# One core: weights loaded one batch later during attention, a 64-row transpose of the left tile's q, the slot maximum compared by VectorE, k copied in two steps

### What does this kernel compute?

```python
k_p = k.reshape(B, H, Sp, 8, D).mean(axis=3)      # B = H = 8, S = 576, Sp = 72, D = 64
v_p = v.reshape(B, H, Sp, 8, D).mean(axis=3)
scores = (q @ k_p.T) / sqrt(D)
x = softmax(scores) @ v_p                          # reshaped to x: 4608 x 512
logits = x @ phi                                   # 32 slots
d = softmax over the 4608 tokens (logits);  slot_input = d.T @ x
for e in range(8):                                 # w1: 512 x 1024, w2: 1024 x 512
    slot_out[e] = relu(slot_input[e] @ w1[e]) @ w2[e]
x = softmax over the slots (logits) @ slot_out
h = x @ w_in                                       # 512 x 1024
solu = h * softmax(h)
out = (layer_norm(solu) * g_ln) @ w_out            # 1024 x 512
```

### What was edited?

Weights: batch 1 loads none, batches 2 to 5 load one half each, batch 6 loads two. The left tile's q is transposed with 128 rows for the first pair of heads only and with 64 rows for the other three. TensorE no longer puts the old `slot_max` beside the transposed maxima; VectorE takes the maximum of the new ones into a tile of its own and compares it with the old one in a second instruction. ScalarE copies the first half of the next batch's k in step 1 and the second in step 2 (both in step 2 before). In the last stage GpSimd stages the next tile ahead of `lo_col`, and in output tile 1 TensorE does two chunks of the output ahead of the next `h_t`. Two semaphores of the final division are one.

```diff
@@ -138,6 +138,7 @@
         ssum = [bump(f"ssum{i}", [P, H]) for i in range(2)]
         srec = [bump(f"srec{i}", [P, H]) for i in range(2)]
         lmax = bump("lmax", [P, SLOTS])
+        lmax_new = bump("lmax_new", [P, 1])
         alpha = [bump(f"alpha{i}", [P, 1]) for i in range(2)]
         dlog = bump("dlog", [P, TILES, SLOTS])
         dexp = bump("dexp", [P, TILES, SLOTS])
...
@@ -430,7 +431,10 @@
                 load_v(b + 1)
                 sp.wait_ge(sem("qT_ps"), b * TILES)
                 load_q(b + 1, 1 - b % 2)
-                load_w((b - 1) // 2, (b - 1) % 2)
+                if b >= 2:
+                    load_w((b - 2) // 2, b % 2)
+                if b == 6:
+                    load_w(2, 1)
                 if b < 6:
                     sp.wait_ge(sem("k_pooled"), b + 2)
                     load_k(b + 2)
...
@@ -612,11 +616,11 @@
             factor(1, 1)
 
             def out_step(i, k, base):
-                if not (isinstance(i, int) and (i + 1 < LEAD or i + 1 >= OUT_TILES)):
-                    lo_col(i + 1, k + 1)
                 if not (isinstance(i, int) and i + 1 >= OUT_TILES):
                     for j, n in made(i + 1, k + 1):
                         stage(j, n)
+                if not (isinstance(i, int) and (i + 1 < LEAD or i + 1 >= OUT_TILES)):
+                    lo_col(i + 1, k + 1)
                 for j, n in made(i, k):
                     factor(j, n)
 
...
@@ -634,23 +638,22 @@
                 act.wait_ge(sem("qT_ps"), num(tile) + 1)
                 copy(qT[bit(tile)][:, :, 0:n], b_qT[:, :].rearrange("p (j n) -> p j n", j=PAIRS)[:, :, 0:n]).then_inc(sem("qT_sb"), 1)
 
-            def both_halves(name, b, out, scale):
-
+            def one_half(name, b, out, scale, hh):
 
                 act.wait_ge(sem(f"{name}_ps"), b + 1)
+                for g, a, n in ((0, 0, 2), (0, 1, 2), (2, 0, 1)):
+                    o, i = fold_piece(out(hh), hh, g, a, n)
+                    last = copy(o, i, scale)
+                if hh:
+                    last.then_inc(sem(f"{name}_sb"), 1)
+
+            def kT_evac(b, par, hh):
+
+                one_half("kT", b, lambda hh: kblk_half(par, hh), 1.0 / POOL / D ** 0.5, hh)
+
+            def vT_evac(b):
                 for hh in range(2):
-                    for g, a, n in ((0, 0, 2), (0, 1, 2), (2, 0, 1)):
-                        o, i = fold_piece(out(hh), hh, g, a, n)
-                        last = copy(o, i, scale)
-                last.then_inc(sem(f"{name}_sb"), 1)
-
-            def kT_evac(b, par):
-
-
-                both_halves("kT", b, lambda hh: kblk_half(par, hh), 1.0 / POOL / D ** 0.5)
-
-            def vT_evac(b):
-                both_halves("vT", b, lambda hh: vpad[hh * D:(hh + 1) * D, :, 1 + hh * HEAD:1 + hh * HEAD + SP], 1.0 / POOL)
+                    one_half("vT", b, lambda hh: vpad[hh * D:(hh + 1) * D, :, 1 + hh * HEAD:1 + hh * HEAD + SP], 1.0 / POOL, hh)
 
             def vT_close(b):
 
...
@@ -741,8 +744,10 @@
                     dat_evac(b - 1)
                 if t == 3:
                     v72_evac(b, par)
+                if t == (2 if first else 1) and not last:
+                    kT_evac(b + 1, 1 - par, 0)
                 if t == 2 and not last:
-                    kT_evac(b + 1, 1 - par)
+                    kT_evac(b + 1, 1 - par, 1)
                 if t == 4 and not last and not first:
                     vT_evac(b + 1)
                 if first:
...
@@ -994,7 +999,9 @@
             def new_max(b, par):
 
                 dve.wait_ge(sem("lmaxT_ps"), b + 1)
-                dve.tensor_reduce(slot_max[par][:, :], b_tail[:, 0:P + 1], AX.X, ALU.max).then_inc(sem("m_ready"), 1)
+                dve.tensor_reduce(lmax_new[:, :], b_tail[:, 0:P], AX.X, ALU.max).then_inc(sem("lmax_new"), 1)
+                dve.wait_ge(sem("lmax_new"), b + 1)
+                dve.tensor_tensor(slot_max[par][:, :], lmax_new[:, :], slot_max[1 - par][:, :], ALU.max).then_inc(sem("m_ready"), 1)
 
             def d_sub(b):
                 dve.wait_ge(sem("mb_ps"), b + 1)
...
@@ -1284,8 +1291,9 @@
                 if not early:
                     pe.wait_ge(sem("qT_sb"), g)
                 for j in range(PAIRS):
-                    i = ql[par][:, j * P:(j + 1) * P] if t == 4 else qb[par][:, t, j * P:(j + 1) * P]
-                    last = pe.transpose(b_qT[:, j * P:(j + 1) * P], i, ident[:, :])
+                    m = P if j == 0 else n
+                    i = ql[par][0:m, j * P:(j + 1) * P] if t == 4 else qb[par][:, t, j * P:(j + 1) * P]
+                    last = pe.transpose(b_qT[:, j * P:j * P + m], i, ident[0:m, 0:m])
                 last.then_inc(sem("qT_ps"), 1)
 
             def scores(tile, early=False):
...
@@ -1387,10 +1395,7 @@
                 if not (isinstance(b, int) and b == 0):
                     pe.wait_ge(sem("slot_acc"), b)
                 for j in range(PAIRS):
-                    pe.matmul(b_tail[32 * j:32 * (j + 1), 0:P], lmax[:, :], ident[:, :], start=True, stop=True, tile_position=(0, 32 * j))
-                for j in range(PAIRS):
-                    last = pe.matmul(b_tail[32 * j:32 * (j + 1), P:P + 1], ident[0:SLOTS, 0:SLOTS], slot_max[1 - par][0:SLOTS, :], start=True, stop=True,
-                                     tile_position=(0, 32 * j))
+                    last = pe.matmul(b_tail[32 * j:32 * (j + 1), 0:P], lmax[:, :], ident[:, :], start=True, stop=True, tile_position=(0, 32 * j))
                 last.then_inc(sem("lmaxT_ps"), 1)
 
             def mb_t(b, par):
...
@@ -1715,8 +1720,11 @@
                     last_out_t(i)
                     return
                 if isinstance(i, int) and i < 3:
+                    ahead_of_h = 2 if i == 1 else 0
+                    if ahead_of_h:
+                        out_t(i, i, range(0, ahead_of_h))
                     h_t(2 * i + 2, 2 * i + 2)
-                    out_t(i, i, range(0, FC // 2))
+                    out_t(i, i, range(ahead_of_h, FC // 2))
                     h_t(2 * i + 3, 2 * i + 3)
                     uT_t(i + 1)
                     out_t(i, i, range(FC // 2, FC))
```

More of the change, by code:

```diff
@@ L1069, in _ @@
             dve.wait_ge(sem("den_acc"), B)
[L1070 to L1073, removed]
+            dve.tensor_scalar(accd1[:, :], acc_den[:, :], TINY, None, ALU.add).then_inc(sem("acc_rec"), 1)
+            dve.wait_ge(sem("acc_rec"), 1)
+            dve.reciprocal(accr[:, :], accd1[:, :]).then_inc(sem("acc_rec"), 1)
+            dve.wait_ge(sem("acc_rec"), 2)
             dve.tensor_scalar(acc_slot[:, :], acc_slot[:, :], alpha[1][:, :], accr[:, :], ALU.mult, ALU.mult).then_inc(sem("slot_acc"), 1)
```

### What does the profiler show before the change?

The page is one execution under the profiler, slowest core; times in us unless marked ns, Lnnn a source line. Parts: engine busy times, 40 slices in busy tenths (PEclk is TensorE's granted clock), DMA queues, the critical chain, the costliest instruction groups (busy, mean ns, idle before and its releaser), DMA issues.

```text
span 457.1 us, 10140 instructions
## 1 busy us (share of the span) xinstructions
PE 438.7 (96%) x3541; PEld 340.7 (75%) x3541; DVE 319.4 (70%) x543; ACT 264.6 (58%) x586; POOL 257.0 (56%) x349
## 2 busy tenths in 40 slices
PE   7699999999999999999989999999999999999997
PEld 6576877778787776444567888888888888888876
DVE  5787696877778783745579997777777777777311
ACT  2587867677776763315268756555655556666210
POOL 3669698787888331102014436666666666666540
PEclk9999999999999999999999999999999999999999
DMA  8979999998979558999800076666666666666642
GB/s 256 285 190 243 390 250 313 325 262 318 329 216 300 189 216 298 342 379 396 313 1 23 25 144 139 134 137 138 138 137 134 135 117 143 129 129 133 149 83 46
DMA packets 125743, 91.71 MB, mean 201 GB/s; under 512 B 104968, under 2 KB 105232, under 8 KB 123792
## 3 DMA queue, kind: packets, MB, share of 16 engines
q1 hardware_dynamic: 120544, 82.08, 65.6%
q10 hardware_dynamic: 5168, 9.24, 6.0%
HBM read 66.13 MB, written 9.44 MB: 165 GB/s over the span
## 4 chain that ended last, share of the span: by engine, by line
PE 72%; DVE 9%; DMA 6%; SPq 5%; ACT 4%; issue 2%; POOL 2%; DVEq 0%; ACTq 0%
PE banks L1688 12%; PE banks L1690 12%; PE banks L1689 12%; PE banks L1300 6%; DMA wslot<-in_moe_w 5%; PE banks L1357 4%; PE banks L1660 3%; PE banks L1409 3%; PE banks L1288 3%; PE banks L1373 3%; SPq L480 2%; PE banks L1550 2%; DVE smax L947 2%; PE banks L1572 2%; PE banks L1381 2%
## 5 line engine op out<-in xcount | busy, mean ns | idle before, releaser
L1688 PE MATMUL banks<-wo_hi,uh 128*128 128x512 f32 x280 | 109.6, 392 | 0.5 <-POOL ul L601 0.4
L1690 PE MATMUL banks<-wo_hi,ul 128*128 128x512 f32 x280 | 109.0, 389 | 0.0
L1689 PE MATMUL banks<-wo_lo,uh 128*128 128x512 f32 x280 | 108.9, 389 | 0.0
L601 POOL TENSOR_TENSOR ul<-u_col,uh 128x1024 fp32r<-128x1024 f32 x30 | 72.1, 2404 | 21.9 <-ACT uh L630 21.9
L524 POOL TENSOR_TENSOR attn<-attn,srec 128x576 f32<-128x576 f32 (+1 forms) x40 | 45.9, 1149 | 33.4 <-DVE srec L963 33.3
L868 ACT ACTIVATE sq<-u,st 128x1024 f32<-128x1024 f32 x36 | 41.5, 1152 | 39.9 <-DVE u L1183 39.9
L1688 PEld LDWEIGHTS banks<-wo_hi,uh 128*128 128x128 f32 x280 | 52.6, 188 | 12.0 <-issue 0.8
L1690 PEld LDWEIGHTS banks<-wo_hi,ul 128*128 128x128 f32 x280 | 52.6, 188 | 11.0
L1689 PEld LDWEIGHTS banks<-wo_lo,uh 128*128 128x128 f32 x280 | 52.6, 188 | 10.7
L1183 DVE SCALAR_TENSOR_TENSOR u<-banks,ex 128x1024 f32<-128x1024 f32 x35 | 42.7, 1223 | 22.0 <-ACT ex L859 21.9
L1173 DVE TENSOR_REDUCE st<-banks 128x1 f32<-128x1024 f32 x35 | 42.7, 1219 | 17.8 <-PE banks L1660 17.7
(11 more groups left out here) (193 smaller groups left out, 782.6 us busy)
## 6 DMA issues: line engine op xcount, KB each, us to landing
wslot<-in_moe_w SPq DMA_DIRECT2D x13, 2048.0 KB, 9.8
u_col<-u_blk SPq DMA_DIRECT2D x240, 64.0 KB, 2.2
qb<-in_q SPq DMA_DIRECT2D x32, 256.0 KB, 6.7
out<-osb ACTq DMA_DIRECT2D x32, 256.0 KB, 2.5
vraw<-in_v SPq DMA_DIRECT2D x8, 640.0 KB, 5.9
kraw<-in_k SPq DMA_DIRECT2D x7, 640.0 KB, 9.8
vraw<-in_v SPq DMA_DIRECT2D x8, 512.0 KB, 4.1
kraw<-in_k SPq DMA_DIRECT2D x7, 512.0 KB, 8.6
```

The source lines that it names most:

```text
L601: pool.tensor_tensor(ul[par][:, :, :].rearrange("p c (q t) -> p (c q) t", q=4), v, uh[par][:, :, :].bitcast(F32).rearrange("p c (q t) -> p ...
L1688: pe.matmul(ps[4 + par], uh[par][:, c, :], wo_hi[:, c, :], start=(c == 0), stop=False)
L1689: pe.matmul(ps[4 + par], uh[par][:, c, :], wo_lo[:, c, :], start=False, stop=False)
L1690: last = pe.matmul(ps[4 + par], ul[par][:, c, :], wo_hi[:, c, :], start=False, stop=(c == FC - 1))
```

### How fast was the old version?

| | |
|---|---|
| median of three runs | 457.84 us (457.25 to 460.86) |
| profiled execution, own time | 458.93 us, span 457.1 us |
| TensorE matmuls | 438.7 us busy, 96% of the span |
| VectorE | 319.4 us, 70% |
| ScalarE | 264.6 us, 58% |
| GpSimd | 257.0 us, 56% |
| HBM read and written | 66.13 MB and 9.44 MB |

### Did it help?

The kernel needs nearly the same time, 0.31% less.

The changed kernel takes 456.56 us, median of 12 runs (456.24 to 457.58), against 458.27 us for the kernel before, median of 12 runs (457.25 to 460.86). The ratio is 0.9969, with a 95% interval of 0.9954 to 0.9984: faster by 0.31%, about 1.4 us (the two medians lie 1.7 us apart; the interval of the ratio is 0.7 to 2.1 us). The profiled execution has a span of 455.7 us, 1.4 us under the 457.1 us of before.

The account below looks back on a forecast made before the run. TensorE was taken to set the pace in attention. Savings of 2.5 us over eight batches and 1.2 us in batches 1 and 2, less 0.2 us at the end, made 3.5 us: 457.8 to 454.3 us, range 452.6 to 457.0.

Parts of the forecast that it names:

- three of the left tile's four save 0.15 us: Attention, transposes of the left tile's q: three at 64 rows save about 0.05 us each, 0.15 us a batch.
- The old maximum's matmuls, 0.17 us a batch: Attention, TensorE: removing the eight small matmuls that brought the old slot maximum saves 0.17 us a batch.
- TensorE as the only limit: Attention from 92.40 us: the chain of waits runs through TensorE's matmuls alone, busy 20.10 of 20.12 us.
- The steady batches, 0.32 us each: Attention: removed matmuls and shorter transposes together save 0.32 us a batch, 2.5 us over eight.
- The opening, 1.2 us forecast: Attention batches 1 and 2: one weight load fewer and half of k copied earlier give back some 1.2 of 1.6 us.
- The end of attention, 0.2 us forecast: Behind the last batch: VectorE's extra comparison has no slack there and is charged 0.2 us.
- The doubled load of batch 6 finds room: Attention, batch 6: the doubled load falls ahead of a stretch at DMA share 0.50, where 2 MB more fits.
- The experts' stage, forecast to neither add nor remove: Experts' stage: it ends in 20.67 us of waiting for weights and moves forward with attention's end, adding or removing nothing.
- the 5 us more that the forecast priced as its rival: Doubled load meets DMA share 1.00 in batch 5; experts' stage waits some 5 us longer, about 459.5 us; no separate chance.
- The reordering in the output tiles: Output tiles: TensorE is full already, so the reordering there brings nothing.

### Why was the prediction wrong in its size?

**The outcome.** The change makes the kernel faster by 0.31% (0.9954 to 0.9984), 1.4 us, where 3.5 us were forecast. The 456.56 us lie within the forecast range of 452.6 to 457.0 us, but only because its upper end allowed for a gain of 0.8 us. By the traces the main cause of the gain is the opening of attention: two stretches that took 20.93 and 20.90 us take 20.16 us each, 1.51 us in all. The traces' difference of 1.4 us is made up of these 1.51 us, 0.76 us before them, which may be spread between executions, nothing from the three steady batches, 0.23 us lost in the last stretch of attention, 0.8 us lost in the experts' stage and 0.2 us won behind it. The main cause of the shortfall is the left tile's transposes: they cost 0.2 us a batch where they were to save 0.15, a difference of 2.8 us over eight batches. With the long transposes back and all else as changed, a batch takes 19.96 us in place of 20.16.

**The step that failed: "three of the left tile's four save 0.15 us".** It took the price of a short transpose from another place, where all five in a row have 64 rows: 0.45 us against 0.69. The saving per transpose was right: with one short transpose of four the block takes 0.68 us, with three 0.59, so each saves 0.045 us. What was left out is the passage from weights of 128 rows to weights of 64 and back. With a single short transpose its weight load starts 0.17 us after the load before it ended, and the scores behind it take 1.18 us in place of 0.98. That makes about 0.34 us a batch for two passages (0.68 + 1.18, less 0.59 + 0.98, plus the 0.045 saved), more than three short transposes save. The Trainium skill says in "TensorEngine Tiling (Array Packing)", under "Key Properties", that changing the tiling mode drains the TensorE. The 0.17 us of idle time ahead of the load of 64 rows fits that; that the change of rows is such a change of mode is my reading, and no run shows the drain itself. Put into the kernel before by themselves, the short transposes make a steady batch 20.32 us and the whole kernel slower, at a ratio of 1.0023 (1.0002 to 1.0043).

The trace of before held the sign of it. Its first steady batch has the transposes of a full tile (L1288), then matmuls whose weights have 64 rows and 32 columns (L1409), then scores (L1300):

```profile
95.41 0.44 PE banks L1288 x4
95.84 0.38 PE banks L1409 x8
96.23 1.18 PE banks L1300 x8
```

The scores take 1.18 us here and 0.98 where weights of 128 rows and 128 columns stand before them. And the four transposes take 0.44 us here, behind weights of full size, while the left tile's four, all of 128 rows in that kernel, take 0.59 us behind a matmul of 64 rows. So the left tile already paid one passage on its way in, and the change, which kept the first of the four at 128 rows, added two. With all four at 64 rows there would be one passage, behind the block; my estimate from 0.045 us each is a saving of some 0.18 us a batch, and that kernel was not run.

**The old maximum's matmuls, 0.17 us a batch: right in the change, but not by itself.** With the transposes long again and all else changed, steady batches take 19.96 us, which is the usual 20.12 of before less 0.16. With this part alone in the kernel before, the steady batches gained 0.03 us each on average. Most of the rest turned into a wait of the logits' matmuls for ScalarE, which was still copying k. The forecast took TensorE as the only limit; ScalarE, busy 15 us of 20, had one place in the batch with no room left, and the copy of k in two steps opened it. That copy alone also brought the one steady batch of before that took 20.25 us down to 20.13, a gain that the forecast did not have.

**The steady batches, 0.32 us each: wrong.** With the transposes long again a batch takes 19.96 us, 0.2 less than the 20.16 that the three averaged before: 0.16 from the old maximum's matmuls, and 0.04 that fit what the split copy gave by itself. The short transposes took the same 0.2. Three stretches took 60.49 us before and 60.49 us after.

**The opening, 1.2 us forecast: right in mechanism, a little small.** The trace shows 1.51 us. With the weights' schedule alone the same stretches take 20.12 and 20.25 us, and GpSimd's 4.8 us of waiting for k are gone. With the copy in two steps alone they take 20.16 and 20.81 us. How much of it reaches the whole time in a typical run was not resolved: these two kernels were timed at 0.9993 (0.9974 to 1.0013) and 0.9995 (0.9977 to 1.0013), and the first of these intervals ends at 1.2 us, below the 1.46 us that the two stretches gave there. So that the opening carries the gain of the timed runs is read from the traces and not shown by a timed run.

**The end of attention, 0.2 us forecast for VectorE's extra instruction behind the last batch: not there.** From the end of attention's last stretch to the first expert it is 13.29 us before (171.60 to 184.89) and 13.28 after (169.56 to 182.84). VectorE's second instruction takes 0.17 us there and stands in the place of the old maximum's matmuls, which took 0.21.

**The doubled load of batch 6 finds room: right, though not all of it in the stretch named.** The stretch with room went from a DMA share of 0.50 to 0.69, from 183 to 247 GB/s. The stretch ahead of it, at 1.00 already, went to 1.08, from 290 to 334 GB/s, and took some 0.9 of the 2 MB by these rates (an estimate); it did not get longer. The last stretch is 18.94 us with the short transposes and 18.75 with the long ones, against 18.71 before, which leaves next to nothing for the load.

**The experts' stage, forecast to neither add nor remove: open.** The first expert begins 2.05 us earlier in the changed kernel's trace, the last weights land only 1.2 us earlier (222.10 against 223.31). In the changed kernel's trace the wait for weights is 21.65 us against 20.67, far from the 5 us more that the forecast priced as its rival, with the doubled load pushing back the weights behind it. But from the first expert to the first row maximum behind that stage one execution of each of the eight kernels took between 44.85 and 46.62 us; the kernel before took 45.79, and the changed kernel is the long end. Single traces can't tell a loss from this spread. From there to the end nothing changed: 226.4 us before, 226.2 after. The reordering in the output tiles brought nothing clear of the spread, as forecast, though it was not run by itself.

**What does not add up.** The weights' schedule, the split copy, VectorE's comparison and the short transposes, each alone in the kernel before, were timed at 0.9993, 0.9995, 0.9986 and 1.0023. Multiplied, these give 0.9997, and the whole change gave 0.9969. With each good to about 0.002 this is no contradiction, but it means that the 1.4 us are not divided among the parts by timed runs. And with only the last of the four transposes short, all else as changed, the kernel took 458.44 us, 1.9 us more than with three short, where the batches account for 0.1 us each, some 0.8 us over eight. The rest of that difference is open.

### What carries over to other kernels?

Before making one matmul in a row of large ones smaller, look in the trace at what follows a matmul whose weights have another number of rows or columns: here going from 128 rows to 64 and back cost about 0.34 us, and a short transpose saved 0.045. Count such changes before and after, on the way in as well. When TensorE sets the pace with other engines at three quarters, a saving on it can still be held up by one late copy; look at the waits of the matmuls just behind the place. A bulk load that has slack is best kept out of the stretch in which a load without slack, here k, is awaited.

### What did the runs show of the hardware?

- Four transposes of 128 rows took 0.59 us, one of 128 with three of 64 also 0.59, and three of 128 with one of 64 took 0.68, with 0.2 us more in the scores behind in both mixed cases. Those 0.59 us of four with 128 rows stood behind a matmul of 64 rows; behind weights of 128 rows and 128 columns four such transposes took 0.44.
- Between weight loads of 128 rows and 128 columns no idle time stood, whether 32 or 128 columns of data streamed past; ahead of a load with 64 columns of weights stood 0.17 us, and the scores with such weights took 1.12 us in place of 0.98.
- With the DMA engines 95% and 99% busy in the two stretches of before, one 2 MB load more or less ahead of them decided whether GpSimd waited for k there: 3.0 to 4.8 us in the four kernels with a load in batch 1, none in the four without.
